# Attention units of 4, 2 and 1 pairs of heads in a fused attention and two-MoE kernel, with the step times written anew

**Profile.** One profiled execution on the slowest core, in us unless ns is written; L12 is line 12 of the kernel. 1 busy time (PEld: TensorE's weight loads), 2 busy tenths in 40 slices (PEclk: granted clock), 3 DMA queues, 4 the chain that ended last, 5 costly groups with the idle time before them and its releaser, 6 DMA issues.

```text
span 707.1 us, 15716 instructions
## 1 busy us (share of the span) xinstructions
PE 692.0 (98%) x6490; PEld 465.6 (66%) x6490; DVE 396.2 (56%) x880; ACT 385.9 (55%) x824; POOL 65.2 (9%) x94
## 2 busy tenths in 40 slices
PE   9899999989999999999999999999999999999998
PEld 8557864568547864676467646784588457855873
DVE  6888797774575447543743486627543663352120
ACT  5577884466575555365545674546465554452230
POOL 2120127230000000220000000220000000000000
PEclk9999999999999999999999999999999999999999
DMA  9489966863066506431253167521523164023000
GB/s 273 97 197 196 275 160 163 168 134 57 21 120 130 110 5 116 101 94 45 57 88 77 23 143 134 125 71 25 118 46 60 23 133 92 2 39 74 17 16 30
DMA packets 158518, 68.12 MB, mean 96 GB/s; under 512 B 144368, under 2 KB 147952, under 8 KB 158448
## 3 DMA queue, kind: packets, MB, share of 16 engines
q1 hardware_dynamic: 158448, 67.13, 43.9%
HBM read 26.74 MB, written 4.72 MB: 44 GB/s over the span
## 4 chain that ended last, share of the span: by engine, by line
PE 80%; DVE 8%; ACT 6%; DMA 3%; issue 2%; POOL 0%; SPq 0%; ACTq 0%; POOLq 0%; DVEq 0%
PE banks L816 24%; PE banks L797 23%; PE banks L779 12%; PE banks L766 11%; PE banks L745 4%; PE banks L718 4%; DMA pT<-halves 3%; DVE halves L901 2%; ACT prob L1052 2%; PE banks L707 1%; ACT halves L1060 1%; DVE nmax L888 1%; PE banks L825 1%; ACT WH L1076 1%; DMA lnT<-ln_split 1%
## 5 line engine op out<-in xcount | busy, mean ns | idle before, releaser
L797 PE MATMUL banks<-x2T_hi,WH 128*128 128x256 f16 x576 | 157.2, 273 | 1.1 <-ACT gbuf L1125 0.5
L797 PE MATMUL banks<-x2T_lo,WH 128*128 128x256 f16 x576 | 157.0, 273 | 0.0
L797 PE MATMUL banks<-x2T_hi,WL 128*128 128x256 f16 x576 | 157.0, 273 | 0.0
L1052 ACT ACTIVATE prob<-banks,nmax 128x64 f32<-128x64 f32 (+8 forms) x144 | 75.2, 525 | 75.4 <-DVE nmax L888 44.1
L816 PE MATMUL banks<-WH,gT_hi 128*128 128x512 f16 x288 | 109.4, 380 | 0.0
L816 PE MATMUL banks<-WH,gT_lo 128*128 128x512 f16 x288 | 109.2, 379 | 0.0
L816 PE MATMUL banks<-WL,gT_hi 128*128 128x512 f16 x288 | 109.2, 379 | 0.0
L981 DVE SCALAR_TENSOR_TENSOR gT_lo<-gbuf,gT_hi 128x512 f16<-128x512 f32 x72 | 50.3, 710 | 96.8 <-ACT gT_hi L1132 96.5
L901 DVE SCALAR_TENSOR_TENSOR halves<-prob,rinv,halves 128x64 f16<-128x64 f32 (+8 forms) x144 | 83.6, 593 | 36.9 <-ACT halves L1060 36.5
L1060 ACT ACTIVATE halves<-prob,rinv 128x64 f16<-128x64 f32 (+8 forms) x144 | 76.0, 556 | 51.3 <-DVE rinv L896 34.3
L779 PE MATMUL banks<-lnT,WH 128*128 128x256 f16 x576 | 95.9, 273 | 0.0
(11 more groups left out here) (94 smaller groups left out, 991.0 us busy)
## 6 DMA issues: line engine op xcount, KB each, us to landing
w_raw<-w SPq DMA_DIRECT2D x12, 512.0 KB, 4.9
out<-osb SPq DMA_DIRECT2D x18, 256.0 KB, 2.9
q_raw<-q SPq DMA_DIRECT2D x16, 256.0 KB, 3.4
k_raw<-k SPq DMA_DIRECT2D x12, 288.0 KB, 3.4
ln_raw<-w SPq DMA_DIRECT2D x6, 512.0 KB, 4.2
v_raw<-va SPq DMA_DIRECT2D x12, 256.0 KB, 2.9
own_raw<-w SPq DMA_DIRECT2D x4, 512.0 KB, 5.2
pT<-halves SPq DMA_TRANSPOSE x80, 3.7
```

The source lines that it names most:

```text
L797: mm = pe.matmul(banks[:, MI_BANK[n % 2], G * j:G * (j + 1)], w2i(b, c, m), (x2T_hi, x2T_lo)[a][:, c], start=(c == 0 and i == 0), stop=(c ...
L1052: act.activation(prob[:, at:at + width(blk)], scores[:, at:at + width(blk)], ACT.Exp, bias=nmax[:, u % 2, i:i + 1], scale=1.0, accum_out=r ...
```

**Old kernel.**

| what | value |
|---|---|
| time, median of 3 runs (lowest to highest) | 708.85 us (708.51 to 708.88) |
| the profiled execution's span | 707.1 us |
| TensorE busy (PE) | 692.0 us, 98% |
| VectorE (DVE), ScalarE (ACT), GpSimd (POOL) busy | 396.2, 385.9, 65.2 us |
| TensorE's share of the chain that ended last | 80% |
| transposing DMAs pT<-halves | 80, median 3.7 us to landing |
| PE busy in the last 17 us (690 to 707) | 13.95 us |

**Computes.**

```python
def _attn_ref(q, k, v):                       # 4 batches, 8 heads, 576 positions, 64 wide
    scores = (1.0 / np.sqrt(D)) * np.matmul(q, k.transpose(0, 1, 3, 2))
    mask = (pos[:, None] // 64) >= (pos[None, :] // 64)
    scores = np.where(mask, scores, -1000000000.0)
    scores = scores - np.max(scores, axis=-1, keepdims=True)
    attn = np.exp(scores)
    attn = attn / (np.sum(attn, axis=-1, keepdims=True) + 1e-09)
    return np.matmul(attn, v)

def _moe_ref(x, w_in, w_out, g_ln):           # 2304 tokens, 512 -> 1024 -> 512
    h = x @ w_in
    e = np.exp(h - np.max(h, axis=-1, keepdims=True))
    solu = h * (e / (np.sum(e, axis=-1, keepdims=True) + 1e-09))
    ln = (solu - mean(solu)) / np.sqrt(var(solu) + 1e-06) * g_ln
    return ln @ w_out

def _moe2_ref(x, w_in, w_out):                # 2304 tokens, 512 -> 2048 -> 512
    h = x @ w_in
    return (h * np.tanh(softplus(h))) @ w_out

out = _moe2_ref(_moe_ref(_attn_ref(q, k, v)))
```

**Patch.** Tile 0 becomes one unit of four pairs of heads, tile 1 two units of two pairs, tiles 2 to 4 stay at one pair: 15 units a batch, 60 in all, each with one transposing DMA. The row maxima, the reciprocals and the zero columns of a unit take all its pairs in one instruction. `exps` and the halves stay one instruction for each pair and block, but in tile 0 VectorE first scales all four pairs (`scale`), and then the high and low halves of four pairs are one instruction each for a block. All scores now lie in the layout of the later units, and `score` waits for all exponentials of the unit before it. The first keys and values come from two arrays of their own, `kf` and `vf`, in which each partition's row of a load is 2 KB in one piece (before: two pieces of 1 KB). `store` is placed apart from `copy_out`, the `warm` transposes are 238 in other places and write to another bank, all the times of TIMES are new, and the program is built with a smaller scratch room for DMA descriptors.

```diff
@@ -61,15 +61,29 @@
 S_BANK, O_BANK = 0, 3
 BA, BB, BC, BD = 4, 5, 6, 7
-EARLY = 8
-UNITS = 20 * BATCH
+PAIRS_AT_ONCE = (4, 2, 1, 1, 1)
+IN_TILE = tuple(PAIRS // n for n in PAIRS_AT_ONCE)
+PER_BATCH = sum(IN_TILE)
+UNITS = PER_BATCH * BATCH
+PLACES = [(b, tile, tuple(range(n * p, n * p + n))) for b in range(BATCH) for tile, n in enumerate(PAIRS_AT_ONCE)
+          for p in range(PAIRS // n)]
 def place(u):
-    return u // 20, u % 20 // 4, u % 4
+    return PLACES[u]
+def first_of(a):
+    return PER_BATCH * (a // 5) + sum(IN_TILE[:a % 5])
...
+def parts_of(u):
+    b, tile, pairs = place(u)
+    return [(i, j) for i in range(len(blocks_of(tile))) for j in range(len(pairs))]
+def at_once(u):
+    return place(u)[1] == 0
+def halvings_of(u):
+    return [(0, None), (1, None)] if at_once(u) else parts_of(u)
...
-def s_place(u, i):
-    return 512 * (u % 2) + 256 * i if u < EARLY else 512 * i
...
+def s_place(u, i, j=0):
+    return 512 * i + j * width(blocks_of(place(u)[1])[i])
 def row_half(u, i, h):
-    return 1 - h if in_quarters(u) and i else h
+    return 1 - h if i else h
...
+WARM = (28, 45, 21, 8, 21, 10, 14, 7, 18, 28, 38,)
...
     "invert": [(u,) for u in N_ALL],
-    "pad": [(u,) for u in N_ALL if u % 4 < 2],
-    "high": BLOCKS_OF_UNITS,
-    "low": BLOCKS_OF_UNITS,
+    "scale": SCALINGS,
+    "pad": [(u,) for u in PADDED],
+    "high": HALVINGS_OF_UNITS,
+    "low": HALVINGS_OF_UNITS,
     "turn": [(u,) for u in N_ALL],
     "value": [(u,) for u in N_ALL],
...
+    "store": [(r, i) for r in range(GROUPS) for i in range(TPG)],
...
-WARM = (33, 17, 8, 32, 4, 28, 7, 8, 4, 8, 56, 32, 13)
-WARM_EARLY = 10
...
-    "solu_in": (2630, 3056, 3238, 3465, 3887, 4026, 4238, 4377, 9577, 9848, 10061, 10320, 11093, 11222, 11352, 11555,
...
+        "solu_in": (2224, 2354, 2484, 2613, 3412, 3542, 3671, 3801, 9424, 9554, 9911, 10041, 10170, 10300, 10430,
...
             def load_first(to, of, j, sem):
-                sp.dma_start(to[:, 2 * j:2 * j + 2], of[2 * j:2 * j + 2, :, 0:FIRST_KEYS].rearrange("p r n -> r p n")).then_inc(sem[j], 16)
+                sp.dma_start(solu[:, to, 512 * j:512 * (j + 1)], of[j]).then_inc(sem[j], 16)
             def load_w(piece):
                 room, n = room_of(piece)
...
                 sp.dma_start(out[tile], osb[:, 0]).then_inc(stored, 16)
-            load_first(k_first_raw, k, 0, k_first_in)
+            load_first(0, kf, 0, k_first_in)
             load_q(0)
-            load_first(k_first_raw, k, 1, k_first_in)
-            load_first(v_first_raw, va, 0, v_first_in)
+            load_first(0, kf, 1, k_first_in)
+            load_first(1, vf, 0, v_first_in)
             load_w(0)
-            load_first(v_first_raw, va, 1, v_first_in)
+            load_first(1, vf, 1, v_first_in)
             load_w(1)
             load_q(1)
             load_w(2)
...
                     turn_ln(*of)
-                if kind == "copy_out":
+                if kind == "store":
                     store(*of)
             sp.wait_ge(stored, 16 * TPG * GROUPS)
@@ -632,11 +671,11 @@
         def _(pool):
             def zero_columns(u):
-                b, tile, p = place(u)
+                b, tile, pairs = place(u)
                 wait(pool, turned[u % 2], 16 * (u // 2))
-                at, n = width(blocks_of(tile)[0]), all_columns(u)
-                both = halves[:, u % 2, 0:2 * n].rearrange("r (a n) -> r a n", a=2)
-                pool.memset(both[:, :, at:at + BLOCK], 0.0).then_inc(pad_done, 1)
+                at = width(blocks_of(tile)[0])
+                every = halves[:, u % 2, 0:2 * all_columns(u)].rearrange("r (a n) -> r a n", a=2 * len(pairs))
+                pool.memset(every[:, :, at:at + BLOCK], 0.0).then_inc(pad_done, 1)
             def v_halves(hi, lo, raw, n):
                 pool.tensor_scalar(hi, raw, 1.0, 0.0, ALU.mult, ALU.add).then_inc(v_hi_done, 1)
...
             def score(u):
-                b, tile, p = place(u)
-                z = u // 4 % 2
-                blocks = blocks_of(tile)
-                if p == 0:
-                    wait_queries(pe, u // 4)
+                b, tile, pairs = place(u)
+                a, blocks = tile_of(u), blocks_of(tile)
+                z = a % 2
+                if u == first_of(a):
+                    wait_queries(pe, a)
                 if b == 0 and tile == 0:
-                    pe.wait_ge(k_lo_done, p // 2 + 1)
+                    pe.wait_ge(k_lo_done, 2)
                 elif tile == (0 if b else 2):
-                    pe.wait_ge(k_lo_done, keys_split(4 * b + p))
-                by_block = in_quarters(u) and in_quarters(u - 1)
-                for i in range(len(blocks)):
-                    if by_block:
-                        pe.wait_ge(exp_done, subs(u - 1) + i + 1)
-                    elif i == 0:
-                        wait(pe, exp_done, subs(u - 1 if u < EARLY else u) if u else 0)
+                    pe.wait_ge(k_lo_done, keys_split(4 * b + pairs[-1]))
+                wait(pe, exp_done, EXPS[u])
                 if tile == 4:
                     for lo, hi in ((0, 512), (512, SEQ)):
                         for term, (qq, kk) in enumerate(((d_hi, k_hi), (d_lo, k_hi), (d_hi, k_lo))):
-                            mm = pe.matmul(scores[:, lo:hi], qq[:, p].rearrange("r h n -> r (h n)"), kk[:, p, lo:hi],
+                            mm = pe.matmul(scores[:, lo:hi], qq[:, pairs[0]].rearrange("r h n -> r (h n)"), kk[:, pairs[0], lo:hi],
                                            start=(term == 0), stop=(term == 2))
                     mm.then_inc(s_done, 1)
                     return
-                for group in ([range(len(blocks))] if in_quarters(u) else [[i] for i in range(len(blocks))]):
+                for j, p in enumerate(pairs):
                     for term, (qq, kk) in enumerate(((q_hi, k_hi), (q_lo, k_hi), (q_hi, k_lo))):
-                        for i in group:
+                        for i in range(2):
                             for h in range(2):
                                 rows, c = slice(DH * h, DH * (h + 1)), row_half(u, i, h)
-                                at = s_place(u, i)
+                                at = s_place(u, i, j)
                                 mm = pe.matmul(scores[BLOCK * c:BLOCK * (c + 1), at:at + width(blocks[i])],
                                                qq[rows, z, P * p + BLOCK * i:P * p + BLOCK * (i + 1)],
                                                kk[rows, p, 0:width(blocks[i])], start=(term == 0), stop=(term == 2),
                                                skip_group_check=True)
-                mm.then_inc(s_done, len(blocks))
+                mm.then_inc(s_done, 1)
             def values(u):
-                b, tile, p = place(u)
-                z, a, nq = u % 2, u // 4, queries(tile)
+                b, tile, pairs = place(u)
+                z, a, nq = u % 2, tile_of(u), queries(tile)
                 if b == 0 and tile == 0:
-                    pe.wait_ge(v_lo_done, p // 2 + 1)
+                    pe.wait_ge(v_lo_done, 2)
                 elif tile == (0 if b else 2):
-                    pe.wait_ge(v_lo_done, keys_split(4 * b + p))
-                if p == 0:
+                    pe.wait_ge(v_lo_done, keys_split(4 * b + pairs[-1]))
+                if u == first_of(a):
                     wait(pe, x_lo_done, o_before(a) + 1)
                 pe.wait_ge(turned[z], 16 * (u // 2 + 1))
                 n, of_heads = chunks_of(tile), pT[:, z].rearrange("r s (h n) -> r (s h) n", h=2)
-                for c in range(n):
-                    for term, (vv, part) in enumerate(((v_hi, 0), (v_lo, 0), (v_hi, 1))):
-                        for h in range(2):
-                            cols = slice(DH * h, DH * (h + 1))
-                            at = 2 * (part * n * len(blocks_of(tile)) + c) + h
-                            if tile == 4:
-                                of = of_heads[:, at]
-                            else:
-                                step = 2 * n + (1 - 2 * h if in_quarters(u) else 0)
-                                of = of_heads[:, at:at + step + 1:step]
-                            mm = pe.matmul(banks[DH * h:DH * (h + 1), o_bank(a), nq * p:nq * (p + 1)], vv[:, p, c, cols], of,
-                                           start=(c == 0 and term == 0),
-                                           stop=(c == chunks_of(tile) - 1 and term == 2), skip_group_check=True)
+                for j, p in enumerate(pairs):
+                    for c in range(n):
+                        for term, (vv, part) in enumerate(((v_hi, 0), (v_lo, 0), (v_hi, 1))):
+                            for h in range(2):
+                                cols = slice(DH * h, DH * (h + 1))
+                                at = 2 * ((part * all_columns(u) + column(u, 0, j)) // P + c) + h
+                                if tile == 4:
+                                    of = of_heads[:, at]
+                                else:
```

(172 more changed lines are left out.)

137 lines of the change are left out of this document (62 added, 75 removed), and 178 rows, old and new, of the table TIMES.

**Forecast.** Bound by TensorE, busy 692.0 of 707.1 us. Gains of 1.5 (fillers), 2.2 (idle), 0.9 (clock) and 0.7 us (second batch) make 5.3, less 0.5 for a new wait: 708.85 less 4.8 is 704.0 us, range 698.5 to 709.5.

**Outcome.** New time over old: 0.9964, so close to no change.

The changed kernel takes 705.4 us (median of 14 runs, 704.49 to 708.84); the kernel before takes 708.63 us in as many (707.27 to 710.76). The medians lie 3.2 us apart. The ratio of the runs is 0.9964, with a 95% interval of 0.9951 to 0.9977, which is 2.6 us less (1.6 to 3.5). The profiled execution of the changed kernel has a span of 704.4 us, that of before 707.1 us. The predicted time was 704.0 us, inside the range, but its terms were not those that came about.

The account below looks back on a forecast made before the run.

Parts of the forecast that it names:

- the first MoE matmuls some 4 us earlier: First batch's start: the first MoE matmuls, at 29.19 us before, come some 4 us earlier, with TensorE's order behind them denser.
- 12 fillers fewer, 1.5 us: Filler transposes, mostly in the first 60 us: 12 of 250 go, out of 32.2 us, saving 1.5 us.
- half of the idle time and half of the clock's loss come back: TensorE from 20 to 60 us: half of 4.5 us idle, 2.2, and half of 1.8 us lost at clock 0.91, 0.9.
- a third of the idle time between 130 and 160 us, 0.7 us: Second batch's first tile: a third of TensorE's 2.25 us of idle time there is won, 0.7 us.
- The new wait at the batches' starts: Batches' starts: four pairs must now be ready together, a loss of 0.5 us taken off the gain.

**Why the prediction came out right, and which steps were wrong.**

I had forecast 704.0 us, 4.8 less than before; measured were 705.4 us, 3.2 less by the medians and 2.6 by the ratio. Direction and range held, but none of the five terms came out at its size, and what brought most of the time was in none of them. Nearly all of the forecast gain lay in the first 60 us, where none reached the end; that a gain of near this size came from elsewhere is luck.

**Main cause.** The gain is made behind the start, where TensorE waits less and has fewer changes between attention and MoE work. I compare from the point at which each kernel has streamed 13.7% of TensorE's columns (about 125 us, the mark). From there on the changed kernel needs 573.7 us where the one before needs 578.7. Half of these 5.0 us are waits, which fell from 4.8 to 2.3 us, above all those for ScalarE's exponentials (2.9 to 0.3 us). The other half is TensorE's own time, with 59 stretches of attention work between the MoE matmuls in place of 65. The gain is complete at 375 us, where 52% of the columns are done: it is 6.1 us by then, and 1.1 us are lost again behind it. Which part of the change took the waits away, the merged units or the new order, no run separates.

The gain also needs that a merged unit issues one transposing DMA. With the same DMAs cut so that there are 80 again, and nothing else changed, the kernel took 709.75 us, a ratio of 1.0011 to the kernel before (0.9992 to 1.003): nothing is left of the gain. SyncE's queue took 2.87 us for the first large transposing DMA and 5.23 us for the four small ones that replace it. In the profiled executions 2.8 us of the loss were there at the mark and 2.0 us came in the second batch; behind 375 us the cut cost nothing. I hadn't given the number of DMAs any term. That doesn't make it the cause of the whole gain: with 80 DMAs the part behind the mark was still 3.0 us faster than in the kernel before, whose TensorE had waited only 0.3 us for transposed halves there. The Trainium skill, page "DMA: Bandwidth & Descriptors", section "Rules for kernel authors", treats the sequencer's issue time as something apart from the DMA engines' bandwidth. The trace agrees: the bytes were the same, 68.12 MB, with 60 issues and with 80.

**The step "the first MoE matmuls some 4 us earlier" held, but not what I built on it.** They started 6.1 us earlier, at 23.1 us. The second MoE layer began at 75.65 us against 75.57: the lead was gone. The way there has other limits, which the row of busy times had shown, VectorE busy for 16 to 19 of every 20 us. With 24 more fillers at 53 us and 44 at 81 us TensorE's clock stayed at 2.4 GHz over the whole start, and that layer still began at 75.53 us, behind a wait for VectorE of 0.9 us; this kernel took 707.99 us.

**The term "12 fillers fewer, 1.5 us" is nothing.** Their time did fall, from 32.2 to 29.8 us, but a filler stands in a wait, and what comes next waits on another engine. The 24 more fillers at 53 us didn't make the second MoE layer later either.

**The terms "half of the idle time and half of the clock's loss come back", 3.1 us together, had the wrong sign.** Idle time between 20 and 60 us rose from 4.5 to 5.5 us, a wait of 2.3 us came at 81 us, and the clock was at 1.2 GHz for 10.2 us of the start in the profiled execution, not for 3.4. That is 3.4 us more of lost work. At the mark the changed kernel was 2.3 us behind. What is missing at the mark is missing at the end. With the wait at 81 us taken away by an earlier step on VectorE, TensorE waited 2.1 us for ScalarE instead and the kernel took 706.42 us, so the wait itself wasn't won. But two profiled executions with only 3.4 us at half clock, of this kernel and of the one with the first loads in 1 KB rows, came to the mark 2.4 and 2.1 us earlier than the changed kernel's, and to their last matmul 2.2 and 2.4 us earlier.

**The term "a third of the idle time between 130 and 160 us, 0.7 us", was too small.** Idle time there fell from 2.25 to 0.83 us. This was the one term at the place of the real gain; the waits behind it, up to 375 us, and TensorE's own time were in no term.

**The new wait at the batches' starts**, for which I took off 0.5 us, isn't in the trace. The waits on the transposed halves grew from 0.3 to 1.7 us behind the mark: 0.6, 0.3 and 0.8 us at 156, 214 and 433 us, the first of them on a unit of two pairs of the second batch's second tile. That is more than the term, and the unit of four pairs had none.

**Missing: what attention work costs TensorE in small pieces.** The prediction said that the change can win only idle time, fillers and clock. I cut the value steps of 27 units in two, with MoE steps between the parts. Over 250 us this gave 9 more stretches of attention work with nearly the same waits, and took 2.5 us longer, 0.28 us for each. (The output of that kernel is wrong; its matmuls are the same in number and shape.) At that price the six stretches that the change removed are 1.7 us of the 2.5 us of own time. The Trainium skill, page "TensorEngine Tiling (Array Packing)", section "Key Properties", says that a change of tiling mode drains TensorE; that fits, since in the traces the scores of the first four tiles use 64 by 64 tiles of the array and the MoE matmuls 128 by 128. No run separates the drain from the other costs at such a border.

The 2 KB rows brought the first score from 7.33 to 7.00 us. With 1 KB rows again the kernel took 706.38 us, and the interval of its ratio, 0.9948 to 0.9988, holds the 0.9964 of the change.

**What stays open.** Cutting up the DMAs, and cutting up TensorE's scores and values of the merged units in two batches, each took back the whole gain, 4.3 and 3.9 us, and the second brought a wait of its own of 2.4 us. The parts aren't additive, and I can't give each its share of 3.2 us. Whether the new order would gain anything with units of one pair wasn't tried, nor were the new layout of the scores, the place of `store` and the smaller scratch room tried alone.

**What to carry to other kernels.**

An early lead is worth what is left of it where the stages meet: compare the starts of the next stage in both traces before a gain in the start is counted. Filler work and its clock are no term of a sum if another engine sets the date on which the wait ends. Ask this for each wait: here it held up to the second MoE layer at 75.6 us, and what was lost behind it was still missing at the end. Where small units share an engine and a queue with large matmuls, count the issues on the queue and the stretches on the engine: here a transposing DMA of a quarter of the size held the queue for 1.3 us, where the whole one took 2.87.

**What was not expected of the hardware.**

- Issue time of a transposing DMA follows its size only in part: 1.7 to 3.0 us for 2,048 columns at the first tiles of the four batches, and 5.2 to 5.3 us for four times 512.
- The same wait of 2.9 us on TensorE was followed by 6.8 us at half clock in the changed kernel's profiled execution and by 3.4 us in that with the first loads in 1 KB rows. Up to the second MoE layer this cost 0.1 us (75.65 against 75.51), since with the clock kept up the work waited for VectorE instead; the 3.4 us at half clock from 83.6 us on came behind that point.
- A value step put off by a few MoE steps cost far more by the buffer that it held (waits on the transposes of 11.7 us, not 2.4) than by the cut itself (2.5 us for 9 more stretches).
